# Low parts of the first MLP's weights: from GpSimd to VectorE's chain of the first chunk

## The chip, the cores and the metric

One core of a Trainium2 chip. The metric is the device time of one execution in microseconds, median of several runs. TensorE (PE) multiplies matrices, VectorE (DVE), ScalarE (ACT) and GpSimd (POOL) work on tiles of 128 partitions, and SyncE's queue (SP) issues the DMAs that load and store.

## The reference

Three stages follow one another. The first is a linear attention with a decaying state, for 4 batches and 8 heads over 768 steps, with 48 elements a head; the second and third are MLPs over the 3072 tokens of 384 elements.

```python
for t in range(S):
    kt, vt, rt, wt = (k[:, :, t], v[:, :, t], r[:, :, t], w[:, :, t])
    cur = np.einsum('bhd,bhe->bhde', u[None] * kt, vt)
    y[:, :, t] = np.einsum('bhd,bhde->bhe', rt, state + cur)
    state = wt[:, :, :, None] * state + np.einsum('bhd,bhe->bhde', kt, vt)
...
gate = 1.0 / (1.0 + np.exp(-(x @ w_gate)))        # 384 x 1536
val = x @ w_val                                   # 384 x 1536
x = (gate * val) @ w_out                          # 1536 x 384
...
g = np.maximum(x @ w_in, 0.0) ** 2                # 384 x 2048
out = g @ w_out2                                  # 2048 x 384
```

## The kernel before, in words

The 768 steps are cut into `NC` = 6 chunks of 128. In a chunk the heads go in `G` = 4 pairs; unit n = 4c + g is pair g of chunk c, for all 4 batches. The attention of chunk c runs beside the first MLP of chunk c - 1; the first chunk has no MLP beside it and has its own code, `first_chunk`, on each engine. The second MLP comes last, tile by tile.

An MLP multiplies in three terms: each operand is split into a rounded high part and a low part, the difference (`three`, L704 to 707). For the weights ScalarE rounds a staged piece of 128x1536 to its high part (`split_weights`, L998, counted by `whi_ready`), and GpSimd subtracts it from the staged piece for the low part (`split_lo`, L534, counted by `wlo_ready`). The first MLP's weights are `NP1` = 9 such pieces, `pieces1`. They share three staging buffers, `stage1`: the load of piece i waits in SP's queue until the low part of piece i - 3 is made (`load_weights`, L395).

The work of a unit in the first chunk, and who does it:

- Block work on VectorE (`work_in_blocks`): products within blocks of 4 steps, in the order `EARLY_ORDER`: `W_STEPS`, `F_STEPS`, `G_STEPS`, then `PAIR_STEPS`, whose last is `sums`. Each counts one in `blk`. The block work of unit n + 1 is spread through iteration n by `ahead`.
- TensorE transposes its results (`transpose_early`, L737), and ScalarE copies them out of PSUM.
- Five levels, 2 to 6 (`next_level`, L1185): VectorE multiplies half of `rd`, half of `kd` and the totals by decays of the level. Before each, ScalarE sets a copy aside (`set_aside`, L878 to 885), and TensorE multiplies those copies (`pair_levels_early`, L610). Between the levels TensorE runs transposes whose results nobody reads (`stay_awake`, L604).
- ScalarE copies the far block from PSUM (`take_far`, L913), and then `near_weights` (L1213) lays the near blocks in it: sixteen masked copies on VectorE, eight a half, each half after its `take_far`.
- TensorE's `attend` (L637) waits for all sixteen, gives the unit's y and, by `key_value`, the state's increment; `next_state` on VectorE adds it in the next iteration.
- GpSimd makes the part of y within blocks (`result_in_blocks`, L330): seven instructions, counted by `ysm`. It waits for unit n's `sums` and for its values, `vt`.

VectorE's iteration n in `first_chunk` (L1277) is one queue in a fixed order: levels 2 to 6 with block work of unit n + 1 between them, `next_state` of unit n - 1 before level 6, the rest of unit n + 1's `PAIR_STEPS`, and then `near_weights`. In the last iteration three of the `PAIR_STEPS` come before `near_weights` and three behind. Behind the loop `split_tile(0)` (L1318) makes the low parts of x, in three pieces, from which the first MLP starts.

GpSimd's queue of the first chunk is, for n = 0 to 3: low part of piece 2n, `result_in_blocks` of unit n, low part of piece 2n + 1; then piece 8. ScalarE rounds piece 2n early in iteration n and piece 2n + 1 at its end (both at the end for n = 0), and piece 8 behind the loop.

SP's queue in `early_window` (L427), for each n: the loads of r, k and w of unit n + 2 (after unit n's `sums`), the load of piece 3 + 2n, `vt` of unit n + 1 (after `result_in_blocks` of unit n), `vn` of unit n + 1, the load of piece 4 + 2n.

Of the kernel before, what the change touches and what calls it, by code (L numbers as in the profile page):

```python
# [51 lines left out]
def build_program(nc, r, k, v, w, u, moe_w_gate, moe_w_val, moe_w_out, moe2_w_in, moe2_w_out, out):  # L52
# [6 lines left out]
    G = H // 2  # L59
# [22 lines left out]
    with ctx:  # L82
# [233 lines left out]
        def staged(stage, i, like):  # L316

            n = 1
            for x in like.shape[1:]:
                n *= x  # L320
            place = stage[:, i % stage.shape[1], 0:n]
            if len(like.shape) == 3:
                place = place.rearrange("p (f n) -> p f n", f=like.shape[1])
            return place
# [177 lines left out]
        @block.gpsimd  # L502
        def _(pool):
            done = [0]

            def then(ins):

                ins.then_inc(const_ready, 1)
                done[0] += 1
                pool.wait_ge(const_ready, done[0])  # L510

            then(nc.gpsimd.memset(ident[:, :], 0.0))
            then(nc.gpsimd.memset(head_mask[:, :], 1.0))
            then(nc.gpsimd.memset(near_mask[:, :, :], 1.0))
            then(nc.gpsimd.affine_select(out=ident[:, :], in_=ident[:, :], compare_op=ALU.not_equal, fill=1.0,
                                         base=0, pattern=[[-1, P]], channel_multiplier=1))

            then(nc.gpsimd.affine_select(out=head_mask[:, 0:1], in_=head_mask[:, 0:1], compare_op=ALU.is_ge,
                                         fill=0.0, base=D - 1, pattern=[[0, 1]], channel_multiplier=-1))
            then(nc.gpsimd.affine_select(out=head_mask[:, 1:2], in_=head_mask[:, 1:2], compare_op=ALU.is_ge,  # L520
                                         fill=0.0, base=-D, pattern=[[0, 1]], channel_multiplier=1))

            for q in range(4):
                for i, h in enumerate((4, 8)):
                    m = near_mask[32 * q:32 * q + 32, i, :].rearrange("p (n i) -> p n i", i=h)
                    for lower in (True, False):
                        sign = 1 if lower else -1
                        then(nc.gpsimd.affine_select(out=m, in_=m, compare_op=ALU.is_ge, fill=0.0,
                                                     base=0 if lower else h - 1,
                                                     pattern=[[-2 * h * sign, 16 // h], [0, h]],  # L530
                                                     channel_multiplier=sign))
            assert done[0] == CONST_DONE

            def split_lo(pieces, stage, i, before):  # L534
                pool.wait_ge(whi_ready, before + i + 1)
                at_least(pool, wlo_ready, before + i)
                _, hi, lo = pieces[i]
                nc.gpsimd.tensor_tensor(lo, staged(stage, i, hi), hi.bitcast(F32), ALU.subtract  # L538
                                        ).then_inc(wlo_ready, 1)

            for n in range(G):
                split_lo(pieces1, stage1, 2 * n, 0)
                pool.wait_ge(wlo_ready, 2 * n + 1)
                result_in_blocks(pool, nc.gpsimd.tensor_tensor, n, 0, n, 0)
                result_in_blocks(pool, nc.gpsimd.tensor_tensor, n, 0, n, 1)
                pool.wait_ge(ysm.sem, ysm.after(n, 7))
                split_lo(pieces1, stage1, 2 * n + 1, 0)
                pool.wait_ge(wlo_ready, 2 * n + 2)
            for i in range(2 * G, NP1):  # L550
                split_lo(pieces1, stage1, i, 0)
            for i in range(NP2):
                split_lo(pieces2, stage2, i, NP1)

# [561 lines left out]
        def _(dve):  # L1116
# [68 lines left out]
            def next_level(n, l):  # L1185

                h = 1 << l
                i = l - 2
                rd = rd_of(n)
                if l == 2:  # L1190
                    dve.wait_ge(td_ready, n + 1)
                else:
                    dve.wait_ge(lev_t.sem, lev_t.after(n, i))
                t = totals[l][:, :].rearrange("p (x two) -> p x two", two=2)
                x = t.shape[1]
                dve.wait_ge(taken_r.sem, taken_r.after(n, i + 1))
                rv = rd[:, :, :].rearrange("p b (n two i) -> p (b n) two i", two=2, i=h)[:, :, 1, :]
                tt(rv, rv, along(t[:, :, 0], [HD, x, h], 2), MUL).then_inc(lev_r.sem, 1)  # L1198
                tt(totals[l + 1][:, :], t[:, :, 0], t[:, :, 1], MUL).then_inc(lev_t.sem, 1)
                if l == 2:  # L1200
                    dve.wait_ge(kd_ready, n + 1)
                dve.wait_ge(taken_k.sem, taken_k.after(n, i + 1))
                kv_ = kd[:, :, :].rearrange("p b (n two i) -> p (b n) two i", two=2, i=h)[:, :, 0, :]
                tt(kv_, kv_, along(t[:, :, 1], [HD, x, h], 2), MUL).then_inc(lev_k.sem, 1)  # L1204
# [8 lines left out]
            def near_weights(n, half):  # L1213

                wait_for(lev_done, 2 * n + half + 1)
                wait_for(far_ready, 2 * n + half + 1)
                for i, h in enumerate((4, 8)):
                    for q in range(4):
                        rows = slice(32 * q, 32 * q + 32)
                        place = att[rows, 2 * half:2 * half + 2, :, 32 * q:32 * q + 32].rearrange(  # L1220
                            "p b h (n two i) -> p (b h) n two i", two=2, i=h)[:, :, :, 1, :]
                        data = psum[rows, MISC, i * 128 + half * 64:i * 128 + half * 64 + 64].rearrange(
                            "p (x n i) -> p x n i", x=B, i=h)
                        mask = along(near_mask[rows, i, :].rearrange("p (n i) -> p n i", i=h),
                                     [32, B, 16 // h, h], 1).bitcast(I32)
                        if i == 1:
                            wait_for(near.sem, near.after(n, 8 * half + q + 1))
                        nc.vector.copy_predicated(place, mask, data).then_inc(near.sem, 1)  # L1228
# [15 lines left out]
            def attention(c, m, g, slot, last):  # L1244
# [28 lines left out]
                elif slot == 8:  # L1273
                    near_weights(n, 1)
                    feed_lo(m, FPU * g + 2)

            def first_chunk():  # L1277

                work_in_blocks(0, 0, W_STEPS + F_STEPS + G_STEPS)
                for n in range(G):  # L1280
                    def ahead(*names):
                        work_in_blocks((n + 1) // G, (n + 1) % G, names)

                    if n == 0:
                        work_in_blocks(0, 0, PAIR_STEPS[:2])
                    next_level(n, 2)
                    if n == 0:
                        work_in_blocks(0, 0, PAIR_STEPS[2:3])
                    else:
                        ahead("rw", "ww")  # L1290
                    next_level(n, 3)
                    if n == 0:
                        work_in_blocks(0, 0, PAIR_STEPS[3:5])
                    else:
                        ahead("rww", "kw", "total")
                    next_level(n, 4)
                    if n == 0:
                        work_in_blocks(0, 0, PAIR_STEPS[5:])
                    else:
                        ahead("rF1", "rF2", "rF3")  # L1300
                    next_level(n, 5)
                    if n == 0:
                        ahead(*W_STEPS, *F_STEPS)
                    ahead(*G_STEPS)
                    if n > 0:
                        next_state(n - 1, n - 1, KV_EARLY)
                    next_level(n, 6)
                    first = PAIR_STEPS if n + 1 < G else PAIR_STEPS[:3]
                    ahead(*first)
                    near_weights(n, 0)  # L1310
                    near_weights(n, 1)
                    ahead(*PAIR_STEPS[len(first):])
                split_tile(0)

            def split_lo(lo, src, hi, ready):
                return tt(lo, src, hi.bitcast(F32), SUB).then_inc(ready, 1)  # L1316

            def split_tile(c):  # L1318
                for i, bank in enumerate(x_banks(c)):
                    dve.wait_ge(xhi_ready, c * KC + i + 1)  # L1320
                    split_lo(x_lo[:, i, :], psum[:, bank, :], x_hi[:, i, :], xlo_ready)
# [98 lines left out]
```

## Time and profile before

| what | value |
|---|---|
| time, median of 3 runs | 1179.68 us (1172.16 to 1179.82) |
| span of the profiled execution | 1175.9 us; nothing is recorded of it outside its span |
| TensorE busy | 1113.1 us, 95% |
| VectorE busy | 673.6 us, 57% |
| ScalarE busy | 495.1 us, 42% |
| GpSimd busy | 86.8 us, 7% |
| first matmul of the first MLP | at 112.95 us |

### The profile page before, as it was taken

The page shows a single profiled execution, that of the slowest core. Times are in us where ns is not written, and L with a number is a line of the kernel's source. Part 1 is how long each engine was busy: PE and PEld are TensorE (multiplying, and loading weights), DVE is VectorE, ACT ScalarE, POOL GpSimd, SP SyncE. Part 2 cuts the span into 40 slices and gives each one's busy share as a digit, 9 for nine tenths or more (in the row PEclk, how much of TensorE's full clock was granted, in tenths as well). Part 3 has the DMA queues.
Part 4 walks back from the last instruction along what each step waited for, and adds up shares of the span by engine and source line. Part 5 has one row for each costly group of instructions (what it writes and reads, how often), then busy time and mean ns, then how long its engine had stood idle before and what let it go on. Part 6 is the DMA issues. An engine that isn't in the chain of part 4 may idle for free.

```text
span 1175.9 us, 22255 instructions
## 1 busy us (share of the span) xinstructions
PE 1113.1 (95%) x8248; PEld 953.7 (81%) x8248; DVE 673.6 (57%) x1772; ACT 495.1 (42%) x1002; POOL 86.8 (7%) x73
## 2 busy tenths in 40 slices
PE   4778999999999999999999999989999999999996
PEld 4667788878887878788788888878999999999995
DVE  5997777677766776777776522353333333333332
ACT  4554555554454445444544442332333332333321
POOL 2762000000000000000000031121000000000000
PEclk9787999999998999999999999999999999999999
DMA  4531111211111111111110042020201001010100
GB/s 152 165 89 34 36 35 35 64 35 35 40 58 35 40 42 57 39 41 49 60 40 16 1 142 73 28 81 1 54 1 54 1 8 48 1 54 0 27 0 27
DMA packets 61305, 52.73 MB, mean 45 GB/s; under 512 B 27152, under 2 KB 55952, under 8 KB 61200
## 3 DMA queue, kind: packets, MB, share of 16 engines
q1 hardware_dynamic: 61200, 51.32, 14.6%
q8 instruction: 66, 1.08, 0.4%
q14 instruction: 39, 0.32, 0.1%
HBM read 41.88 MB, written 9.44 MB: 44 GB/s over the span
## 4 chain that ended last, share of the span: by engine, by line
PE 78%; DVE 13%; issue 4%; ACT 2%; SPq 1%; DMA 1%; DVEq 0%; ACTq 0%
PE psum L705 22%; PE psum L707 22%; PE psum L706 21%; DVE att L1228 4%; PE psum L647 3%; PE psum L576 3%; PE psum L645 2%; PE psum L567 2%; DVE g_lo L1316 1%; PE psum L653 1%; DVE rd L1198 1%; SPq L379 1%; PE psum L582 1%; DVE kd L1204 1%; ACT rz L878 1%
## 5 line engine op out<-in xcount | busy, mean ns | idle before, releaser
L705 PE MATMUL psum<-x_hi,w_hi 128*128 128x512 f32 x720 | 290.0, 403 | 0.0
L707 PE MATMUL psum<-x_hi,w_lo 128*128 128x512 f32 x720 | 285.6, 397 | 0.0
L706 PE MATMUL psum<-x_lo,w_hi 128*128 128x512 f32 x720 | 285.2, 396 | 0.0
L1379 DVE SCALAR_TENSOR_TENSOR g_full<-psum,g_full 128x512 f32<-128x512 f32 x96 | 66.4, 692 | 186.9 <-ACT g_full L1088 186.9
L1316 DVE TENSOR_TENSOR g_lo<-g_full,g_hi 128x512 fp32r<-128x512 f32 x168 | 124.9, 743 | 80.5 <-ACT g_hi L853 79.8
L853 ACT CAST g_hi<-g_full 128x512 fp32r<-128x512 f32 x168 | 104.4, 622 | 138.4 <-DVE g_full L1379 70.2
L707 PEld LDWEIGHTS psum<-x_hi,w_lo 128*128 128x128 f32 x720 | 136.9, 190 | 30.1
L705 PEld LDWEIGHTS psum<-x_hi,w_hi 128*128 128x128 f32 x720 | 137.7, 191 | 27.7 <-issue 3.4
L706 PEld LDWEIGHTS psum<-x_lo,w_hi 128*128 128x128 f32 x720 | 137.4, 191 | 24.8
L1088 ACT ACTIVATE g_full<-psum 128x512 f32<-128x512 f32 x96 | 57.5, 599 | 199.8 <-PE psum L707 199.8
L705 PE MATMUL psum<-w_hi,g_hi 128*128 128x384 f32 x384 | 130.9, 341 | 7.4 <-DVE g_lo L1316 7.4
L707 PE MATMUL psum<-w_hi,g_lo 128*128 128x384 f32 x384 | 131.0, 341 | 0.0
L706 PE MATMUL psum<-w_lo,g_hi 128*128 128x384 f32 x384 | 130.1, 339 | 0.0
L538 POOL TENSOR_TENSOR w_lo<-stage,w_hi 128x1536 fp32r<-128x1536 f32 (+1 forms) x19 | 62.7, 3300 | 720.6 <-ACT w_hi L853 691.4
L1328 DVE TENSOR_TENSOR g_full<-g_full,psum 128x512 f32<-128x512 f32 x72 | 49.3, 684 | 111.0 <-PE psum L707 107.1
L878 ACT ACTIVATE rz<-rd,head_mask 96x256 f32<-96x256 f32 x220 | 99.9, 503 | 23.5 <-DVE rd L1198 23.3
L1228 DVE COPY_PREDICATED att<-near_mask,psum 32x64 f32<-32x64 int32 x384 | 85.7, 223 | 23.2 <-ACT att L916 12.3
L705 PE MATMUL psum<-g_hi,w_hi 128*128 128x512 f32 x216 | 88.1, 408 | 0.2 <-DVE g_lo L1316 0.2
L707 PE MATMUL psum<-g_hi,w_lo 128*128 128x512 f32 x216 | 84.6, 392 | 0.0
L706 PE MATMUL psum<-g_lo,w_hi 128*128 128x512 f32 x216 | 84.2, 390 | 0.0
L705 PEld LDWEIGHTS psum<-w_hi,g_hi 128*128 128x128 f32 x384 | 72.7, 189 | 13.5 <-DVE g_lo L1316 8.2
L706 PEld LDWEIGHTS psum<-w_lo,g_hi 128*128 128x128 f32 x384 | 72.9, 190 | 4.0
(124 smaller groups left out, 1467.3 us busy)
## 6 DMA issues: line engine op xcount, KB each, us to landing
stage<-in_moe_w_out SPq DMA_DIRECT2D x7, 768.0 KB, 4.6
vt<-in_v SPq DMA_DIRECT2D x48, 96.0 KB
vn<-in_v SPq DMA_DIRECT2D x48, 96.0 KB, 4.5
x_scratch<-x_out SPq DMA_DIRECT2D x18, 256.0 KB, 2.1
x_in<-x_scratch SPq DMA_DIRECT2D x6, 768.0 KB, 4.5
out_y<-o_sb SPq DMA_DIRECT2D x24, 192.0 KB
rt<-in_r SPq DMA_DIRECT2D x44, 96.0 KB
kt<-in_k SPq DMA_DIRECT2D x44, 96.0 KB
```

The source lines that it names most:

```text
L538: nc.gpsimd.tensor_tensor(lo, staged(stage, i, hi), hi.bitcast(F32), ALU.subtract).then_inc(wlo_ready, 1)
L576: last = mm(far[2 * h * i:2 * h * i + h, :, 2 * h * i + h:2 * h * (i + 1)], ks[l][:, b, h * i:h * (i + 1)], rz[l][:, b, :, h * i:h * (i + 1)],
L705: mm(o, a_hi, b_hi, start=first, stop=False, skip_group_check=True)
L706: mm(o, a_hi, b_lo, start=False, stop=False, skip_group_check=True)
L707: return mm(o, a_lo, b_hi, start=False, stop=last, skip_group_check=True)
L853: return nc.scalar.copy(hi, src).then_inc(ready, 1)
L878: last = nc.scalar.activation(dst, src, ACT.Copy, scale=head_mask[:, head:head + 1])
L1088: nc.scalar.activation(g_full[:, f % 2, :], psum[:, 4 + f % 4, :], ACT.Relu).then_inc(relu_ready, 1)
L1228: nc.vector.copy_predicated(place, mask, data).then_inc(near.sem, 1)
L1316: return tt(lo, src, hi.bitcast(F32), SUB).then_inc(ready, 1)
L1328: tt(g_full[:, f % 2, :], g_full[:, f % 2, :], psum[:, VAL, :], MUL).then_inc(g_ready, 1)
L1379: nc.vector.scalar_tensor_tensor(g_full[:, f % 2, :], psum[:, 4 + f % 4, :], 0.0, g_full[:, f % 2, :], op0=ALU.max, op1=MUL).then_inc(q_re ...
```

## The change

GpSimd makes no low parts of `pieces1` any more; it keeps `result_in_blocks`, and later the low parts of the second MLP's weights. VectorE makes the nine, by `weights_lo`: in iteration 0 pieces 0 and 1 before `near_weights`; in iterations 1 to 3 piece 2n before level 5 and piece 2n + 1 before `near_weights`; piece 8 behind the loop, before `split_tile`. `weights_lo(i)` waits for ScalarE's rounding of piece i and counts in `wlo_ready` as GpSimd did.

```diff
             for n in range(G):
-                split_lo(pieces1, stage1, 2 * n, 0)
-                pool.wait_ge(wlo_ready, 2 * n + 1)
                 result_in_blocks(pool, nc.gpsimd.tensor_tensor, n, 0, n, 0)
                 result_in_blocks(pool, nc.gpsimd.tensor_tensor, n, 0, n, 1)
                 pool.wait_ge(ysm.sem, ysm.after(n, 7))
-                split_lo(pieces1, stage1, 2 * n + 1, 0)
-                pool.wait_ge(wlo_ready, 2 * n + 2)
-            for i in range(2 * G, NP1):
-                split_lo(pieces1, stage1, i, 0)
             for i in range(NP2):
                 split_lo(pieces2, stage2, i, NP1)
...
+            def weights_lo(i):
+                dve.wait_ge(whi_ready, i + 1)
+                _, hi, lo = pieces1[i]
+                split_lo(lo, staged(stage1, i, hi), hi, wlo_ready)
+
             def first_chunk():
...
                         work_in_blocks(0, 0, PAIR_STEPS[5:])
                     else:
                         ahead("rF1", "rF2", "rF3")
+                    if n > 0:
+                        weights_lo(2 * n)
                     next_level(n, 5)
...
                     next_level(n, 6)
                     first = PAIR_STEPS if n + 1 < G else PAIR_STEPS[:3]
                     ahead(*first)
+                    if n == 0:
+                        weights_lo(0)
+                    weights_lo(2 * n + 1)
                     near_weights(n, 0)
                     near_weights(n, 1)
                     ahead(*PAIR_STEPS[len(first):])
+                for i in range(2 * G, NP1):
+                    weights_lo(i)
                 split_tile(0)
```

## Rows read from the trace of the kernel before

**Rows 1.** Busy us by engine in four stretches: PE, PEld, DVE, ACT, POOL; clock, DMA.

```profile
33.04:60.81 27.77, 21.38 (x217) 19.44 (x217) 27.10 (x52) 12.79 (x26) 20.13 (x16) 0.69 0.53 165
...
60.81:82.72 21.91, 16.10 (x217) 14.53 (x217) 21.12 (x53) 12.55 (x26) 12.90 (x10) 0.90 0.39 111
...
82.72:102.40 19.68, 17.55 (x208) 16.19 (x208) 18.92 (x50) 11.25 (x22) 10.88 (x10) 0.76 0.00 1
...
120.00:150.00 30.00, 28.77 (x257) 23.52 (x256) 23.68 (x79) 15.58 (x36) 0.00 (x0) 1.00 0.12 34
```

**Rows 2.** Waits of VectorE, 18 to 104 us: total, times, longest.

```profile
DVE rd L1198 <- ACT rz L878: 0.2, 1, 0.2
```

**Rows 3.** Timeline of VectorE: start us, us, engine, line, operation, out<-in.

```profile
37.08 3.30 DVE L1170 TENSOR_TENSOR tb<-ww 128x96 f32<-128x96 f32 x1
...
40.64 3.41 DVE L1199 TENSOR_TENSOR total<-total 96x16 f32<-96x16 f32 x1
...
50.07 3.40 DVE L1198 TENSOR_TENSOR rd_early<-rd_early,total 96x256 f32<-96x256 f32 x1
...
60.84 1.92 DVE L1198 TENSOR_TENSOR rd<-rd,total 96x256 f32<-96x256 f32 x1
...
72.95 3.68 DVE L1139 TENSOR_TENSOR pairs<-rt_early,kt_early 128x288 f32<-128x288 f32 x1
...
82.76 1.30 DVE L1198 TENSOR_TENSOR rd_early<-rd_early,total 96x256 f32<-96x256 f32 x1
```

**Rows 4.** Groups of VectorE, 120 to 600 us: busy us, mean ns of one, idle.

```profile
L1198 DVE TENSOR_TENSOR rd<-rd,total 96x256 f32<-96x256 f32 x86 | 35.9, 417 | 32.6 <-ACT rz L878 32.0
...
L1316 DVE TENSOR_TENSOR g_lo<-g_full,g_hi 128x512 fp32r<-128x512 f32 x51 | 34.9, 685 | 0.5
...
L1139 DVE TENSOR_TENSOR pairs<-rt,kt 128x288 f32<-128x288 f32 x17 | 7.7, 451 | 0.0
```

**Rows 5.** Timeline of GpSimd: two of its nine subtractions.

```profile
36.77 3.49 POOL L538 TENSOR_TENSOR w_lo<-stage,w_hi 128x1536 fp32r<-128x1536 f32 x1
...
72.40 3.92 POOL L538 TENSOR_TENSOR w_lo<-stage,w_hi 128x1536 fp32r<-128x1536 f32 x1 [4.65 <-issue]
```

**Rows 6.** Timeline of VectorE in the third iteration and behind the fourth.

```profile
62.69 0.84 DVE L1199 TENSOR_TENSOR total<-total 96x64 f32<-96x64 f32 x1
...
67.24 0.24 DVE L1157 TENSOR_TENSOR kw<-kt_early,wt_early 128x96 f32<-128x96 f32 x1
...
78.71 4.01 DVE L1228 COPY_PREDICATED att<-near_mask,psum 32x64 f32<-32x64 int32 x16
...
111.08 0.69 DVE L1316 TENSOR_TENSOR x_lo<-psum,x_hi 128x512 fp32r<-128x512 f32 x1 [3.34 <-ACT x_hi L853]
```

**Rows 7.** Timeline of SP's queue: a weight piece, then vt of unit 1.

```profile
31.25 0.33 SPq L400 DMA_DIRECT2D stage<-in_moe_w_val  x1
...
36.72 1.13 SPq L385 DMA_DIRECT2D vt<-in_v  x2
```

**Rows 8.** Timeline of TensorE: attend of three units, transposes, last level product.

```profile
60.96 0.43 PE L645 MATMUL psum<-state,rd_early 96*128 96x96 f32 x2 [1.44 <-DVE att L1228]
...
72.18 1.06 PE L567 MATMUL psum<-ident,kg 128*96 128x128 f32 x4
...
82.87 0.71 PE L645 MATMUL psum<-state,rd 96*128 96x96 f32 x2 [3.84 <-DVE att L1228]
...
95.98 1.09 PE L576 MATMUL psum<-rz,ks 96*64 96x128 f32 x8
...
102.54 0.71 PE L645 MATMUL psum<-state,rd_early 96*128 96x96 f32 x2 [2.13 <-DVE att L1228]
...
106.89 0.98 PE L647 MATMUL psum<-vn,att 128*128 128x48 f32 x4
```

**Rows 9.** Busy us by engine in two stretches of the fourth iteration, granted clock.

```profile
84.00:88.00 4.00, 4.00 (x21) 4.00 (x20) 4.00 (x9) 2.78 (x7) 3.84 (x6) 0.50 0.00 0
...
92.00:96.00 4.00, 4.00 (x93) 3.43 (x84) 3.96 (x8) 1.55 (x2) 2.32 (x1) 0.98 0.00 0
```

## The prediction

> **What bounds the kernel now.** I read the busy time by stage first. From 113 us on TensorE is the limit, with 28.77 us busy in 30 us [rows 1]; nothing of the change runs there, so its time can only come from the first chunk, where TensorE has no MLP work yet. In that chunk each of the four iterations of `first_chunk` ends with the sixteen masked copies of `near_weights`; these end at 33.04, 60.81, 82.72 and 102.40 us. Between those ends VectorE is busy 27.10 of 27.77 us, 21.12 of 21.91 and 18.92 of 19.68 [rows 1]. VectorE's waits from 18 to 104 us agree: once the load of u is in, the one line left is 0.2 us for ScalarE [rows 2]. So VectorE's queue sets the end of the chunk, and a microsecond taken off or put on it counts whole, as long as nothing else comes last.
>
> But a busy VectorE is not all work. Seven of its instructions last 1.3 to 3.7 us, six of them shown (the seventh is at 94.23 us, the twin of the one at 72.95) [rows 3]. Their shapes are small: the 128x288 product that takes 3.68 us here takes 451 ns in the steady chunks, where GpSimd does nothing [rows 3, 4]. Each ends just as one of GpSimd's nine 128x1536 subtractions ends: GpSimd's at 36.77 + 3.49 = 40.26, VectorE's at 37.08 + 3.30 = 40.38; GpSimd's at 72.40 + 3.92 = 76.32, VectorE's at 72.95 + 3.68 = 76.63 [rows 3, 5]. An instruction of VectorE that reads two SBUF operands stands still until GpSimd's has ended. The masked copies, which read PSUM, don't: sixteen took 4.01 us [rows 6].
>
> **What goes.** The excess of the stalled instructions over their own lengths, 0.42 and 0.45 us for the two shapes of [rows 4] and about 0.2 for the two smaller ones: 3.1 + 3.2 + 3.0 in the second iteration, 1.5 + 3.2 in the third, 0.9 + 3.2 in the fourth [rows 3]; 9.3, 4.7 and 4.1, together 18.1 us. The ninth subtraction stalls VectorE behind the last masked copy, beside TensorE's work, and counts nothing.
>
> **What comes.** Nine subtractions of 128x1536 on VectorE. No row of before has one. The same subtraction over 512 columns takes 685 ns, a product over 256 columns 417 [rows 4]: 1.05 ns a column, so 685 + 1024 x 1.05 = 1.76 us. The next instruction starts 0.07 us before the end of the one ahead (60.84 + 1.92 = 62.76, against a start at 62.69 [rows 3, 6]), so 1.7 us of queue. Bounds: 0.7 us, if width cost nothing beyond 512 columns, and 3.5 us, what GpSimd takes [rows 5]. I take 1.7, since the 512-column row is the same instruction at a third of the length. Two stand in each iteration, 3.4 us; the ninth comes after the last iteration, where TensorE still runs the last `attend` and VectorE idles 3.34 us before the last x_lo until ScalarE has rounded x [rows 6]: nothing, and 1.7 if that cover went.
>
> **What moves.** GpSimd's seven instructions of the block result, y(n), now start without a subtraction ahead of them. Where they meet VectorE's two-operand products both take turns: in the third iteration eight VectorE instructions from 62.69 to 67.24 take 4.55 us [rows 6]; at the price above, 1.05 ns a column and 0.07 of overlap, their 64 to 256 columns come to about 1.95, so y costs 2.6 us. y(0) I count at half, 1.3, since it began at 31.3 us, under the masked copies. After the change y(n) waits for the last step of unit n's block work (`sums`) and for its vt. y(0) can start at 22.4 us, in the middle of the first iteration: cost 0 to 2.6, I take 1.3, the cost it had. y(1) needs vt(1), which SP issues only after the load of weight piece 3, and that waits for the first subtraction, at 31.25 us before and about then after [rows 7]; vt(1) went out at 36.72, behind y(0), and can now follow the piece at once, but with its flight y(1) again meets the products of the second iteration: 2.6 as before, 0 at best. y(2) and y(3) have their vt early and start when `sums` of the iteration before ends, just behind the new subtraction, so some 4 us of a y that takes about as long as those 4.55 lie under the masked copies [rows 6]; of 2.6 us I leave 1.0 (bounds 0 and 2.6), a gain of 1.6 each.
>
> SP's queue is passed by nothing else, but its weight loads are released by VectorE's subtractions now. Piece 3 goes out when it did and is wanted by ScalarE at the end of the second iteration; pieces 4 to 8 have half an iteration or more each. ScalarE's rounding of a piece is ready before VectorE's new wait for it in each place, since VectorE reaches that place behind at least 2 us of products; the wait is free, and what queues behind it are the level products.
>
> **The sum along VectorE.** First end: 33.0 + 3.4 + 1.3 = 37.7. Second iteration: 27.8 - 9.3 - 1.3 + 3.4 = 20.6. Third: 21.9 - 4.7 - 1.6 + 3.4 = 19.0. Fourth: 19.7 - 4.1 - 1.6 + 3.4 = 17.4.
>
> What is late next is TensorE. In the fourth iteration it runs without a pause from 82.87 to the end of the last level product at 95.98 + 1.09 = 97.1, 14.2 us, the first half at a granted clock of 0.50, 1.2 GHz, after 3.84 us of idleness [rows 8, 9]. Behind that come ScalarE's copy (0.7 us) and the masked copies (4.0). So an iteration that starts at the low clock takes at least 18.9 us, and 1.9 more, 20.8, where the next unit's transposes lie in it (two groups of 1.06 us at most [rows 8], less overlap). The second iteration starts cold, as TensorE now idles longer before it (the two subtractions stand there): 20.8 instead of 20.6. The third may start warm, as it did after only 1.44 us of idleness [rows 8], since a second iteration with TensorE as its limit leaves as short a pause: VectorE's 19.0, 2 us of idleness behind it. The fourth I take cold: 18.9 instead of 17.4. The end of the last masked copies: 37.7 + 20.8 + 19.0 + 18.9 = 96.4, against 102.4: 6.0 us earlier.
>
> Then `attend`. It ran from 102.54 to 106.89 + 0.98 = 107.87 at the low clock, after 2.13 us of idleness, 5.3 us; the one at 60.96 took 2.7, its matmul pair 0.43 us against 0.71: the full clock, 2.4 GHz [rows 8]. With TensorE as the limit of the fourth iteration the pause before it shrinks to about 1.4 us, like the one at 60.96. I take half of the 2.6: 1.3. Together 7.3 us; with `attend` cold it would be 6.0, with it warm 8.6.
>
> The profiled execution spans 1175.9 us, and nothing is recorded around it; the median is 3.8 higher and the runs spread from 1172.16 to 1179.82. The saving is in absolute time, so I take it off the median: 1179.7 - 7.3 = 1172.4, and a span of about 1168.6.
>
> A rule speaks against the change. The Trainium skill (Perfetto Trace Analysis, Optimizing Scalar/DVE Operations) says that work may be offloaded from a saturated VectorE, to GpSimd too, and adds that between these two it might not help because they share a read port. The first half would leave the new subtractions as a plain loss; the second is what the stalled rows show. I keep the first as a rival.
>
> **Rivals.**
> *TensorE stays at its full clock.* If the pauses stay under those that were followed by the low clock, VectorE alone counts, and the y work hides better: 36.4 + 19.3 + 19.0 + 17.4 = 92.1, and 2.6 for `attend`: 12.9 us, 1166.8. For it: after 1.44 us of idleness the matmuls ran at full speed; against: after 2.13 us they didn't [rows 8], and iterations that VectorE bounds leave about 2.
> *Half of it.* y costs 2.6 in every iteration and all later ones start cold: 39.0 + 20.8 + 20.8 + 19.0 = 99.6, with `attend` cold: 3 us saved, 1176.7. For it: turns are taken wherever both run [rows 6].
> *TensorE cold throughout: slower.* The first iteration's pause is nearly 7 us. If the clock doesn't come back within an iteration, its chain is all at 1.2 GHz: the 5 us or so that ran at the full clock take some 3.5 more, so 14.2 + 1.9 + 3.5 = 19.6, and 4.7 to the end of the copies, 24.3; twice that, and 22.4 without transposes for the last, give 37.7 + 71.0 = 108.7, 6.3 late: 1186. It decides as soon as the low clock lasts longer than about 16 us of an iteration. Against: in the fourth iteration it had risen again by 92 to 96 us, at 0.98 [rows 9].
> *The refund doesn't come: slower.* The stretched instructions only fill time in which VectorE would wait for ScalarE or TensorE. Then four iterations gain 3.4 each, 13.6, and lose 4.5 of y: 9 slower, 1189. The skill's page named above gives this, were its first half all. Against: ScalarE is waited for 0.2 us in 86 [rows 2].
>
> **How the numbers follow.** Forecast 0.55, full clock 0.2, half 0.16, cold 0.05, no refund 0.04. One per cent (11.8 us) is about what a measurement of this kernel can tell from no change. Below 1167.9 lies the full-clock rival for the most part, and a little of the forecast: 0.22. Above 1191.5 only the edge of the two slower ones: 0.03. Between: 0.75. The range takes in the full-clock rival with the spread of the runs, 1163, and the half with its own, 1181.
>
> **What would show it.** Right: no VectorE instruction of the first chunk except the new ones above 1.5 us; the new ones at 1.7 to 1.8; y(2) and y(3) on GpSimd beside the masked copies; last masked copy near 96 us; the first MLP matmul about 7 us sooner than 112.95. Wrong: new VectorE waits for ScalarE's copy of the far block of over 1 us an iteration (TensorE is the limit earlier than I hold), or a ScalarE wait for a weight load.

## The result, and the profile after

The changed kernel took 1167.9 us (median of 8 runs, 1163.52 to 1172.01) against 1180.09 for the kernel before: a ratio of 0.9909, 95% interval 0.9885 to 0.9933. The medians lie 12.2 us apart; by the ratio the gain is 10.7 us of 1180, with 7.9 and 13.6 as the ends, which is the figure used below. The profiled execution spans 1164.3 us, 11.6 less than before. Measured again later beside other kernels, the same code gave 1173.8 us and 0.9954 (0.9937 to 0.9971), 5.4 us; the experiments come back to that.

Busy time by engine over the three iterations from one end of the masked copies to the next, in the columns of [rows 1]:

```profile
38.42:58.94 20.52, 16.18 (x217) 14.54 (x217) 19.80 (x55) 12.45 (x26) 11.24 (x14) 0.92 0.55 167
58.94:77.86 18.92, 17.43 (x217) 16.09 (x217) 17.30 (x54) 12.33 (x26) 4.67 (x8) 0.82 0.46 137
77.86:94.26 16.40, 14.82 (x208) 13.58 (x208) 15.63 (x51) 10.83 (x22) 0.00 (x0) 0.90 0.00 1
```

The copies end at 38.42, 58.94, 77.86 and 94.26 us. The second iteration is 20.52 us long instead of 27.77, the third 18.92 instead of 21.91, the fourth 16.40 instead of 19.68; the first ends 5.4 later. TensorE's granted clock, the third number from the end, reads 0.92, 0.82, 0.90; for the same iterations in [rows 1] it was 0.69, 0.90, 0.76. In the fourth it was below the full clock for one stretch only:

```profile
80.00:84.00 4.00, 4.00 (x53) 3.77 (x53) 3.79 (x12) 2.69 (x8) 0.00 (x0) 0.57 0.02 4
```

VectorE's timeline, the lines that answer to [rows 3] and [rows 6]:

```profile
31.05 3.42 DVE L1322 TENSOR_TENSOR w_lo<-stage,w_hi 128x1536 fp32r<-128x1536 f32 x2
...
45.14 1.75 DVE L1322 TENSOR_TENSOR w_lo<-stage,w_hi 128x1536 fp32r<-128x1536 f32 x1
...
73.82 4.04 DVE L1222 COPY_PREDICATED att<-near_mask,psum 32x64 f32<-32x64 int32 x16 [0.81 <-ACT att L910]
...
87.66 0.45 DVE L1133 TENSOR_TENSOR pairs<-rt,kt 128x288 f32<-128x288 f32 x1
...
90.24 4.02 DVE L1222 COPY_PREDICATED att<-near_mask,psum 32x64 f32<-32x64 int32 x16
...
100.47 0.69 DVE L1322 TENSOR_TENSOR x_lo<-psum,x_hi 128x512 fp32r<-128x512 f32 x1 [1.48 <-ACT x_hi L847]
```

The subtractions of 1536 columns take 1.75 us, two of them 3.42. They are now the longest of VectorE's two-operand instructions: the 128x288 product that stood 3.68 us at 72.95 and 94.23 is back at 0.45. The copies take 4.0 us as before. In the third iteration they began 0.81 us late, at ScalarE's copy: the first sign of another engine coming last. Behind the chunk the wait for x has shrunk from 3.34 to 1.48 us, since the ninth subtraction stands there.

GpSimd's timeline, the first and the last instruction of y(1), y(2) and y(3):

```profile
40.34 0.83 POOL L347 TENSOR_TENSOR y_blk<-vt,a_blk 128x384 f32<-128x384 f32 x1 [13.40 <-DMA vt<-in_v]
...
44.84 2.29 POOL L357 TENSOR_TENSOR y_blk<-y_blk,vtmp 128x96 f32<-128x96 f32 x1
54.03 1.64 POOL L347 TENSOR_TENSOR y_blk<-vt,a_blk 128x384 f32<-128x384 f32 x1 [6.90 <-DMA vt<-in_v]
...
58.69 0.39 POOL L357 TENSOR_TENSOR y_blk<-y_blk,vtmp 128x96 f32<-128x96 f32 x1
72.35 1.35 POOL L347 TENSOR_TENSOR y_blk<-vt,a_blk 128x384 f32<-128x384 f32 x1 [13.27 <-DMA vt<-in_v]
...
76.74 0.39 POOL L357 TENSOR_TENSOR y_blk<-y_blk,vtmp 128x96 f32<-128x96 f32 x1
```

y(2) ran from 54.03 to 59.08 and y(3) from 72.35 to 77.13, each beside a subtraction's tail and the masked copies (54.90 to 58.94, 73.82 to 77.86): no turns with VectorE's products. y(1) still met them, since its vt had only just landed; its last instruction, 0.39 us in y(2) and y(3), took 2.29 and ended at 47.13, just behind VectorE's 1.75 us subtraction (45.14 to 46.89). What y(2) and y(3) waited for last was their vt, too: they began 0.7 and 1.0 us after the `sums` they need had ended (at 53.31 and 71.34).

TensorE's timeline, the lines that answer to [rows 8], with the first matmul of the first MLP:

```profile
59.08 0.43 PE L639 MATMUL psum<-state,rd_early 96*128 96x96 f32 x2 [2.07 <-DVE att L1222]
...
78.00 0.43 PE L639 MATMUL psum<-state,rd 96*128 96x96 f32 x2 [1.50 <-DVE att L1222]
...
88.39 1.09 PE L570 MATMUL psum<-rz,ks 96*64 96x128 f32 x8
...
94.41 0.43 PE L639 MATMUL psum<-state,rd_early 96*128 96x96 f32 x2 [1.59 <-DVE att L1222]
...
96.69 0.57 PE L641 MATMUL psum<-vn,att 128*128 128x48 f32 x4
...
102.34 0.78 PE L699 MATMUL psum<-x_hi,w_hi 128*128 128x512 f32 x1
```

The pauses before `attend` are 2.07, 1.50 and 1.59 us. The last `attend` runs 2.85 us, to 97.26, at the high clock, against 5.33. The first MLP matmul starts at 102.34 instead of 112.95, 10.6 us sooner, which is all but 1.0 of the shorter span.

### The profile page after: what moved, and what is told of

Read it like the earlier page. It is cut to its first block, busy times and chain, and to the rows that moved or that the text cites. A ratio compares the mean times of both kernels' runs of the same rounds, so it can differ in the third digit from the quotient of the medians.

```text
span 1164.3 us, 22246 instructions
## 1 busy us (share of the span) xinstructions
PE 1107.3 (95%) x8248; PEld 948.7 (81%) x8248; DVE 664.2 (57%) x1781; ACT 493.9 (42%) x1002; POOL 53.7 (5%) x64
## 4 chain that ended last, share of the span: by engine, by line
PE 80%; DVE 12%; issue 3%; ACT 2%; SPq 1%; DMA 1%; DVEq 0%; ACTq 0%
PE psum L699 22%; PE psum L701 22%; PE psum L700 22%; DVE att L1222 4%; PE psum L641 3%; PE psum L570 3%; PE psum L639 2%; PE psum L561 2%; DVE g_lo L1322 1%; PE psum L647 1%; PE psum L576 1%; SPq L379 1%; ACT rz L872 1%; DVE kd L1198 1%; DVE rd L1192 1%
## 5 line engine op out<-in xcount | busy, mean ns | idle before, releaser
L701 PEld LDWEIGHTS psum<-w_hi,g_lo 128*128 128x128 f32 x384 | 72.6, 189 | 0.0
```

The source lines that it names most:

```text
L701: return mm(o, a_lo, b_hi, start=False, stop=last, skip_group_check=True)
```

## The experiments

Each ratio is to the kernel before, measured beside the experiment; its medians there were 1176.8, 1180.57 and 1178.29 us. The changed kernel itself was measured again only beside the last two experiments, so a difference of two or three us between two kernels is read from their profiles, one of each, and not from the medians.

**Is VectorE's queue still the end?** Each subtraction twice:

```diff
             def weights_lo(i):
                 dve.wait_ge(whi_ready, i + 1)
                 _, hi, lo = pieces1[i]
+                tt(lo, staged(stage1, i, hi), hi.bitcast(F32), SUB).then_inc(once, 1)
+                dve.wait_ge(once, i + 1)
                 split_lo(lo, staged(stage1, i, hi), hi, wlo_ready)
```

> The changed kernel, with each of the nine subtractions done twice on VectorE. Theory: VectorE's queue sets the end of the chunk, so eight more of 1.7 us on it cost their whole 13.4 us: 1181 us (1178 to 1186), as slow as before the change. Rival: TensorE's chain sets the end already and the new subtractions lie beside it: under 1174 us.

Measured: 1182.33 us, ratio 1.0038 (1.0019 to 1.0057) to the kernel before. Its last copies end at 109.26 us, 15.0 later than in the changed kernel, for eight instructions of 1.75 us on the chain: 14.0, and 0.9 of a wait. VectorE's time counts whole in this direction; the rival is out.

**How much less would pay?** The subtractions cut to 8 columns, so that the low parts of the first MLP's weights are left out but for those:

```diff
+            nc.gpsimd.memset(w1_lo[:, :, :, :].bitcast(F32), 0.0).then_inc(once, 1)
+            nc.gpsimd.memset(w2_lo[:, :, :].bitcast(F32), 0.0).then_inc(once, 1)
...
-                split_lo(lo, staged(stage1, i, hi), hi, wlo_ready)
+                split_lo(lo[cols], staged(stage1, i, hi)[cols], hi[cols], wlo_ready)
```

> The changed kernel, with the nine subtractions cut to 8 columns each; it leaves out the low parts of the first MLP's weights but for those columns (zero is written there ahead of the chunk). VectorE's queue gets some 13 us shorter. Theory: TensorE's chain takes over at 16 us (clock high) to 19 us (clock low) an iteration, so only about half comes out: 1160 us (1157 to 1163), with VectorE waiting 1 to 3 us for ScalarE's far copy in three iterations. Rival: VectorE alone counts: 1154.5 us.

Measured: 1162.77 us, ratio 0.9861 (0.9831 to 0.9891). The last copies end at 89.65, 4.6 us sooner, for 12.7 us less on VectorE's queue. VectorE's waits in it, and the copies of its fourth iteration:

```profile
DVE att L1225 <- ACT att L913: 7.2, 4, 4.3
```

```profile
81.12 0.16 DVE L1327 TENSOR_TENSOR w_lo<-stage,w_hi 128x8 fp32r<-128x8 f32 x1
85.60 4.05 DVE L1225 COPY_PREDICATED att<-near_mask,psum 32x64 f32<-32x64 int32 x16 [4.32 <-ACT att L913]
```

The time went into waits for ScalarE's copy of the far block, 7.2 us in all, 4.32 of them in the fourth iteration; that copy waits for TensorE's last level product. So the two chains lie side by side: more work on VectorE costs all of its time, less brings about a third in these profiles.

**What stopped VectorE before?** GpSimd does eight subtractions in the old places again, of one tile (`one`, piece 0's high part) from itself into an area that the ninth subtraction writes later (`spare`); the second kernel has `nc.gpsimd.memset(spare, 0.0)` in its stead.

```diff
+            def beside(i):
+                pool.wait_ge(whi_ready, i + 1)
+                at_least(pool, beside_done, i)
+                nc.gpsimd.tensor_tensor(spare, one, one, ALU.subtract).then_inc(beside_done, 1)
+
             for n in range(G):
+                beside(2 * n)
                 result_in_blocks(pool, nc.gpsimd.tensor_tensor, n, 0, n, 0)
                 result_in_blocks(pool, nc.gpsimd.tensor_tensor, n, 0, n, 1)
                 pool.wait_ge(ysm.sem, ysm.after(n, 7))
+                beside(2 * n + 1)
...
+                dve.wait_ge(beside_done, 2 * G)
                 for i in range(2 * G, NP1):
                     weights_lo(i)
```

> The changed kernel, with GpSimd again doing eight 128x1536 subtractions in their old places, now of one tile from itself into a spare area, beside the same work on VectorE. Theory: GpSimd's reads of SBUF stop VectorE's two-operand products for up to 3.3 us each, less where they meet masked copies: 14 to 20 us slower than the changed kernel, 1185 us (1178 to 1190), above the kernel before. Rival: the stalls came from the place of the subtractions in the order of waits, not from GpSimd running: about 1168 us.

> As the run with GpSimd's reads, but GpSimd's eight instructions only write the spare 128x1536 area (a memset). Theory: only a GpSimd instruction that reads SBUF stops VectorE: within 1.5 us of the changed kernel, 1168 us. Rival: any GpSimd work of that size in that place stops it, or delays the block results behind it: 5 us or more slower.

Measured: 1183.56 us, ratio 1.0051 (1.0025 to 1.0078), with the reads, and 1168.9 us, 0.9929 (0.9904 to 0.9955), with the writes alone. VectorE and GpSimd in the kernel whose GpSimd reads:

```profile
37.47 2.44 DVE L1200 TENSOR_TENSOR rd_early<-rd_early,total 96x256 f32<-96x256 f32 x1
39.83 2.76 DVE L1201 TENSOR_TENSOR total<-total 96x64 f32<-96x64 f32 x1
...
54.09 3.00 DVE L1141 TENSOR_TENSOR pairs<-rt,kt 128x288 f32<-128x288 f32 x1
```

```profile
36.88 5.63 POOL L546 TENSOR_TENSOR w_lo<-w_hi 128x1536 fp32r<-128x1536 f32 x2
...
53.54 3.23 POOL L546 TENSOR_TENSOR w_lo<-w_hi 128x1536 fp32r<-128x1536 f32 x1 [5.62 <-issue]
```

and in the kernel whose GpSimd writes:

```profile
46.63 1.38 POOL L546 MEMSET w_lo<- 128x1536 f32 x1
```

```profile
47.02 0.41 DVE L1200 TENSOR_TENSOR rd_early<-rd_early,total 96x256 f32<-96x256 f32 x1
47.35 0.15 DVE L1201 TENSOR_TENSOR total<-total 96x4 f32<-96x4 f32 x1
```

GpSimd's subtraction at 53.54 ends at 56.77, and the 128x288 product issued at 54.09 lasts 3.00 us, to 57.09: the stall of [rows 3] is back. Beside the write from 46.63 to 48.01 the products keep their 0.41 and 0.15 us. So it is GpSimd's reading of SBUF that stops VectorE's products of two SBUF operands. The Trainium skill (SBUF — State Buffer, Who interferes with whom) says that a VectorE instruction with two SBUF inputs contends with a GpSimd instruction that reads SBUF, and not with one that only writes it; both halves agree with these rows.

The total of the run with writes shows less than its rows. A write takes 1.38 us where the subtraction took some 3.4, and it shifts the block results: y(0) falls beside VectorE's pair of subtractions and the masked copies, so the first iteration ends 2.6 us sooner (35.82), while y(2) and y(3) now meet VectorE's products and the third and fourth iteration last 20.38 and 18.68 us instead of 18.92 and 16.40. That the median came out near the changed kernel's is the sum of these shifts.

**Where does TensorE come last?** Pieces 6 to 8 moved behind the last copies, 3.4 us off VectorE's fourth iteration:

```diff
-                    if n > 0:
+                    if 0 < n < G - 1:
                         weights_lo(2 * n)
...
-                    weights_lo(2 * n + 1)
+                    if n + 1 < G:
+                        weights_lo(2 * n + 1)
...
-                for i in range(2 * G, NP1):
-                    weights_lo(i)
+                weights_lo(2 * G - 2)
                 split_tile(0)
+                for i in range(2 * G - 1, NP1):
+                    weights_lo(i)
```

> The changed kernel, with pieces 6, 7 and 8 subtracted behind the last masked copies alone. Theory: in the fourth iteration TensorE and ScalarE are ready only 0.2 us before VectorE, so 3.4 us less on VectorE bring 0.2 to 0.5 us: 1167.5 us (1166 to 1169). Rival: VectorE alone counts: 1164.5 us.

Measured: 1167.43 us, ratio 0.9885 (0.9859 to 0.991). The copies of its fourth iteration:

```profile
89.57 4.05 DVE L1222 COPY_PREDICATED att<-near_mask,psum 32x64 f32<-32x64 int32 x16 [3.01 <-ACT att L910]
```

They end at 93.62, 16.38 us behind those of the third (77.24); the changed kernel's fourth took 16.40. The 3.4 us became a wait of 3.01 for ScalarE: in the fourth iteration nothing was left to win on VectorE. It is the profile that decides here: the rival's 1164.5 us lies within the run's spread, 1162.79 to 1169.37.

**What does the clock add?** The five idle transposes ahead of the last `attend` taken out (`stay_awake(Y_EARLY, 5)` becomes 0):

> The changed kernel without the five idle transposes (10 matmul records) ahead of the last attend. Theory: TensorE then idles about 2.9 us before it instead of 1.6, the granted clock falls to 1.2 GHz and attend takes 5.3 us instead of 2.8: 2.5 us slower, 1170.4 us (1169 to 1172), which is the part of the gain that came from the clock there. Rival: the clock holds without them: no difference.

Measured: 1172.35 us, ratio 0.9933 (0.9911 to 0.9955).

```profile
93.80 0.71 PE L639 MATMUL psum<-state,rd_early 96*128 96x96 f32 x2 [2.70 <-DVE att L1222]
...
104.21 0.78 PE L699 MATMUL psum<-x_hi,w_hi 128*128 128x512 f32 x1
```

Copies end at 93.66, but the first MLP matmul starts at 104.21, 10.55 us behind them instead of 8.08: after a pause of 2.70 us the pair takes 0.71 us, 1.2 GHz. That is the 2.5 us expected, in one profile of each; the median can't show it, since the changed kernel's own were 1167.9 and 1173.8.

**The block results later.** GpSimd holds y(0) to y(2) until the next unit's `sums`, with and without the moved pieces:

```diff
             for n in range(G):
+                if n + 1 < G:
+                    pool.wait_ge(blk.sem, blk_all(n + 1))
                 result_in_blocks(pool, nc.gpsimd.tensor_tensor, n, 0, n, 0)
```

> The changed kernel, with GpSimd's block results of units 0 to 2 held until the next unit's sums are done, so that they run beside VectorE's reduction and masked copies. Theory: y(0) and y(1) no longer take turns with VectorE's products, 2.6 us saved in each of the first two iterations; y(3), whose values load later, now meets the products of the fourth and costs up to 2.6 there: net 2.6 us faster than the changed kernel, 1165.3 us (1163 to 1168). Rival: the turns cost nothing that TensorE's chain didn't cover: no difference.

> The changed kernel, with the late block results and with VectorE's subtractions of pieces 6, 7 and 8 moved behind the last masked copies (7 and 8 behind the last low part of x). Theory: VectorE's fourth iteration gets 3.4 us shorter, which takes the turns of y(3); but TensorE's chain there ends only 0.2 us before VectorE, so of the 3.4 at most the 2.6 of y(3) come out: 1163 us (1160 to 1166). Rival: VectorE alone counts: 1162 or less; or ScalarE's first sigmoid waits for the pieces: slower than the late results alone.

Measured: 1167.6 us, 0.9907 (0.9872 to 0.9941), and 1167.69 us, 0.9898 (0.9866 to 0.9931). The copies end at 91.73 and 90.23 us, 2.5 and 4.0 sooner, and the first MLP matmul starts at 101.24 and 98.85, 1.1 and 3.5 sooner: in the first of them the last `attend` fell to the low clock midway. But the medians are those of the changed kernel in its first measurement, and the spans of the profiled executions are only 0.3 and 0.8 us shorter: the rest of the lead was lost behind the first MLP matmul. That called for all of them on one chip, with a third kernel that adds idle transposes in TensorE's pauses:

```diff
-                        stay_awake(Y_EARLY, 13)
+                        stay_awake(Y_EARLY, 13 if n > 0 else 30)
...
                     attend(n, 0, n, Y_EARLY)
+                    if n + 1 == G:
+                        pe.wait_ge(kh_ready, G)
+                        stay_awake(TR, 5)
...
                 transpose_x(0, 2)
+                stay_awake(TR, 10)
```

> The changed kernel again, unaltered, so that the next two can be set against it on one chip: 1168 us (1165 to 1171), 0.991 of the kernel before.

> The kernel with late block results and pieces 6 to 8 behind the last masked copies, again. Its profile had the first MLP matmul 3.5 us sooner than the changed kernel, but its median was no lower. Theory: the 3.5 us are real and the spread of the runs hid them: 3 to 4 us below the changed kernel of this call. Rival: they are given back, since the first MLP matmuls then run at 1.2 GHz longer and ScalarE's first sigmoid waits for the last pieces: at most 1 us below it.

> As the kernel with late block results and late pieces, and with idle transposes added where TensorE paused: 17 more calls ahead of the first attend, 5 behind the last one and 10 behind the last transposes of x. Theory: TensorE keeps 2.4 GHz into the second iteration, the last transposes and the first MLP matmuls: 0.7 us in the second iteration, 0.9 in the transposes and 1.9 in the first matmuls, 3.5 us below the kernel without them, 1161 us (1158 to 1165). Rival: the clock falls there whatever TensorE does, or the idle transposes come in the way: no faster.

Measured: the changed kernel 1173.8 us, 0.9954 (0.9937 to 0.9971); the late pieces and results 1167.44, 0.9911 (0.988 to 0.9942); with more idle transposes 1167.89, 0.9898 (0.987 to 0.9927). The surprise is the first. The same code as in the result section, in the columns of [rows 1], and VectorE's waits in it:

```profile
38.05:59.68 21.63, 20.13 (x217) 18.63 (x217) 19.85 (x55) 12.42 (x26) 11.77 (x14) 0.70 0.53 163
59.68:80.02 20.34, 18.84 (x217) 17.34 (x217) 17.31 (x55) 12.34 (x26) 4.33 (x7) 0.75 0.43 122
80.02:99.45 19.43, 17.85 (x208) 16.35 (x208) 15.74 (x52) 10.93 (x22) 0.00 (x0) 0.74 0.00 1
```

```profile
DVE att L1222 <- ACT att L910: 6.2, 3, 2.9
```

```profile
38.20 0.71 PE L639 MATMUL psum<-state,rd 96*128 96x96 f32 x2 [3.97 <-DVE att L1222]
...
107.68 0.78 PE L699 MATMUL psum<-x_hi,w_hi 128*128 128x512 f32 x1
```

Here the granted clock is 0.70, 0.75 and 0.74 in the three iterations, they last 21.63, 20.34 and 19.43 us, and VectorE waits 6.2 us for ScalarE's far copy. The copies end at 99.45 and the first MLP matmul starts at 107.68, 5.3 us later than in the other profile of the same kernel. The span is 8.8 us longer, 1173.1 against 1164.3; the other 3.5 us lie behind that matmul, in code that both share. What makes the clock fall or hold stays open. The second iteration here fell behind a pause of 3.97 us, against 1.32 there, where TensorE had run its first iteration at the low clock and so paused less; but the third and fourth fell too, behind pauses of 1.50 us, and behind the same 1.50 the other profile's fourth was low for some 4 us only. In the 20 runs of the changed kernel the time goes with the mean clock: from 1163.52 us at 0.977 to 1175.35 at 0.964 (one, 1168.48 at 0.977, lies off). This second measurement and the two beside it ran on another chip than the experiments above; the chip of the first is not on record, so a part of the chip in the difference is not excluded.

The late pieces and results lie 6.4 us below the changed kernel measured beside them; the expectation was 3 to 4, the intervals overlap by a hair, and the kernel's own six runs reach from 1162.39 to 1172.84. It is the better of the kernels where they were set against each other, and by how much stays open. The added idle transposes bring nothing. The profile with them:

```profile
74.48 0.71 PE L641 MATMUL psum<-state,rd 96*128 96x96 f32 x2 [3.72 <-DVE att L1228]
...
98.07 2.47 PE L604 MATMUL psum<-ident 128*128 128x128 f32 x10
...
101.65 2.40 PE L604 MATMUL psum<-ident 128*128 128x128 f32 x20
...
104.35 0.48 PE L701 MATMUL psum<-x_hi,w_hi 128*128 128x512 f32 x1
```

and the profile without them, of the late pieces and results beside it:

```profile
74.71 0.71 PE L641 MATMUL psum<-state,rd 96*128 96x96 f32 x2 [3.72 <-DVE att L1224]
...
100.44 0.47 PE L701 MATMUL psum<-x_hi,w_hi 128*128 128x512 f32 x1
```

Here the clock is high at the first MLP matmul without any help (0.47 us), and that matmul comes 6.8 us behind the last copies, which end at 93.68. With the added transposes it is as high, but the two groups stand 4.9 us in TensorE's way behind `attend`, and the first MLP matmul comes 9.2 us behind the copies, which end at 95.12. The pause of 3.72 us ahead of the fourth iteration is in both and is no effect of theirs.

## Why the prediction was right, step by step

- *What goes.* Right. No product of the chunk stands 1.3 to 3.7 us any more, and the run with GpSimd's reads brings the stalls back. "Stands still until GpSimd's has ended" is not the whole of it: beside the first of GpSimd's nine subtractions VectorE kept its pace, and GpSimd stood (last section).
- *What comes.* Right: 1.75 us against 1.76, 3.42 the pair, and doubling them costs 15.0 us.
- *y(0).* Too low: VectorE's stretch in the first iteration, from level 5's first product to the start of what follows the next unit's `sums`, was 6.74 us (22.27 to 29.01) and became 9.43 (21.62 to 31.05): 2.7 us where 1.3 stood. The first end was 38.42 instead of 37.7; it would have been 39.1, had the stretch not begun 0.65 us sooner than in the profile of before, which is luck.
- *y(1).* Right, about 2.6 us; *y(2) and y(3)* cost nothing where 1.0 each was left. Their vt was not early, as held, but came last, and so they began beside the subtraction, where it was GpSimd that stood: 1.64 and 1.35 us for the first instruction, against 0.83 in y(1).
- *The second and third iteration.* 20.52 against 20.8, 18.92 against 19.0, with 0.81 us of it a wait for ScalarE.
- *"The fourth I take cold: 18.9 instead of 17.4."* This is the term that failed: 16.40. TensorE paused 1.50 us ahead of it, not some 2, began at the high clock and was low from about 80 to 84 us only (0.57 there); VectorE's 17.4 less the 1.0 of y(3) set the end. It was mis-sized by 2.5 us in the first profile; in the second, where the iteration did run cold for half of its time, it lasted 19.43.
- *`attend`.* Half of 2.6 was counted, 2.5 came. The 1.0 us more behind the first MLP matmul was in no term, and nothing shows that it is of the change: from that matmul to the end the changed kernel itself took 1061.96 us in one profile and 1065.42 in the other.
- *The sum.* 7.3 us forecast, 10.7 measured (7.9 to 13.6), 1172.4 against 1167.9, between the forecast and the rival of the full clock. The second measurement, 5.4 us, lies on the other side, between the forecast and "half of it": in that profile every iteration after the first ran at the low clock for about half of its time or more, with 21.63, 20.34 and 19.43 us where the prediction held 20.8 for such an iteration and 18.9 for the last. The two-sided place of the clock was in the prediction; that one kernel would show both was not. So the mechanism was right, and that 7.3 lies between the two measurements owes something to luck.
- *What would show it.* The sign of being wrong, waits for ScalarE's far copy of over 1 us an iteration, was not there in the first profile (0.81 us, once). In the second it was, in all three: 1.07, 2.22 and 2.92 us. There TensorE was the limit earlier than the prediction held.
- *The slower rivals.* The refund came. In the second profile the low clock lasted some 10 to 13 us of an iteration, not over 16.

## What to carry to other kernels

An engine that is busy 97% of a stretch may be standing still: compare each instruction's length with the same shape where the neighbour is idle. In this kernel the work that GpSimd did "beside" VectorE was paid on VectorE, where GpSimd read SBUF and VectorE's instruction had two operands there, and at GpSimd's pace: some 3 us for most of the subtractions. Put on VectorE itself it cost about half, 1.75 us. Once the stalls are gone, look for the chain that lay just beneath, and for what its length hangs on: here TensorE's clock, which makes one measurement of such a kernel too few.

## What the runs showed that was not expected

The same kernel's first chunk ended at 94.26 us in one profile and at 99.45 in another, and the gain was measured as 10.7 and as 5.4 us. The kernel before spreads as well: its runs beside the experiments reach from 1171.93 us at a mean clock of 0.972 to 1184.26 at 0.963, and its medians from 1176.8 to 1180.57. Only one profile of it is there, so where its time goes and comes is not shown.

And the stop works in both directions. After the change a GpSimd instruction of 0.39 us took 2.29 beside VectorE's 1.75 us subtraction, at no cost there. In the kernel before, the first of GpSimd's subtractions took 5.77 us, where the others took 3.4 to 3.9, while VectorE's products beside it kept their length:

```profile
25.45 5.77 POOL L538 TENSOR_TENSOR w_lo<-stage,w_hi 128x1536 fp32r<-128x1536 f32 x1 [18.65 <-DVE kg L1183]
```

```profile
26.48 0.45 DVE L1139 TENSOR_TENSOR pairs<-rt_early,kt_early 128x288 f32<-128x288 f32 x1
```
